# Reordering the per-unit preparation of a chunked complex-decay attention across five engines

## The edit

Work is put at other places in the streams, buffers are shared, and waits follow suit. The scratch `s4` of the ratio has one buffer for all units but unit 1, where it had two, and the ratio check writes its squares into the other scratch tile. ScalarE's `seed` goes from `i == 0` to `i == 1`, its `ratio_check` from `i == 1` to `i == 0`, and `sines` from the end of a unit to the step after. VectorE's `unit_check` goes from `i == 0` to `i == 1`, `ratio` from the end of `i == 1` to near the start of `i == 2`, and `place` ahead of the scan. GpSimd makes both sums of angles together, in another order of operands. `rank_rows` uses the bank of the phases and stands ahead of the transposes of the inputs on TensorE.

```diff
@@ -129,7 +129,7 @@
         stage_at = top[0]
         a_raw = [cols(take(ND), ND) for _ in range(2)]
         n_at = top[0]
-        s1, s2, s3, s4_even = [cols(take(ND), ND) for _ in range(4)]
+        s1, s2, s3, s4 = [cols(take(ND), ND) for _ in range(4)]
         body_at = top[0]
 
         def unit_rows(t):
@@ -144,8 +144,8 @@
         second_at = top[0]
         m2_f[1], w1_f[1], sn_f[1] = [cols(take(NW), NW) for _ in range(3)]
         a_second = [cols(second_at + x * ND, ND) for x in range(2)]
-        s3_second = cols(second_at + 2 * ND, ND)
-        assert second_at + 3 * ND <= top[0]
+        s3_second, s4_second = [cols(second_at + (2 + x) * ND, ND) for x in range(2)]
+        assert second_at + 4 * ND <= top[0]
         half_way = top[0]
         a2_flat = cols(take(NW), NW)
         th_sum = [cols(take(BANK), BANK) for _ in range(3)]
@@ -162,7 +162,6 @@
         late_end = top[0]
         p_end = cols(take(2 * G), 2 * G).rearrange("p (b i g) -> p b i g", b=2, i=K)
         fill_row = cols(take(XW), XW)
-        s4 = [s4_even, cols(take(ND), ND)]
         a2, th, qp, kp = [unit_rows(t) for t in (a2_flat, th_flat, q_flat, k_flat)]
         cp, w1u, sn, cs = [[unit_cols(t) for t in pair] for pair in (m2_f, w1_f, sn_f, cs_f)]
 
@@ -248,11 +247,10 @@
 
         A2_BANK, PH_BANK, Q_BANK, K_BANK, A_BANK, KV_BANK, Y_BANK = 0, 1, 2, 3, 4, 6, 7
         assert HP * RW <= BANK
-        RANK_BANK = KV_BANK
-        RANK_COL = HP * 2 * D
+        RANK_BANK = PH_BANK
+        RANK_COL = 0
         COUNT_COL = RANK_COL + CE
         OKAY_COL = COUNT_COL + E
-        assert OKAY_COL < BANK
 
         consts = sem("consts")
         a_loaded = [sem("a_loaded_0"), sem("a_loaded_1")]
@@ -398,7 +396,7 @@
 
         def ratio_of(m):
 
-            return s3_second if m == 1 else s3, s4[m % 2]
+            return (s3_second, s4_second) if m == 1 else (s3, s4)
 
         def prepared(k):
 
@@ -665,22 +663,20 @@
             def unit_th(i):
                 return th_flat[:, i * BANK:(i + 1) * BANK]
 
-            def first_sum(n):
+            def sum_angles(n):
                 pool.wait_ge(theta_done, n + 1)
                 if n:
                     pool.wait_ge(phase_done, K * n)
+                if n % 2 == 0:
+                    nc.gpsimd.tensor_tensor(th_sum[0], unit_th(0), unit_th(1), ALU.add).then_inc(sums_done, 1)
+                    if n + 1 < U:
+                        pool.wait_ge(sums_done, 2 * n + 1)
+                    nc.gpsimd.tensor_tensor(th_sum[1], th_sum[0], unit_th(2), ALU.add).then_inc(sums_done, 1)
+                else:
                     pool.wait_ge(sums_done, 2 * n)
-                before, i = (unit_th(1), 0) if n % 2 == 0 else (th_sum[1], 0)
-                nc.gpsimd.tensor_tensor(th_sum[0], before, unit_th(i), ALU.add).then_inc(sums_done, 1)
-
-            def second_sum(n):
-                pool.wait_ge(sums_done, 2 * n + 1)
-                at, i = (1, 2) if n % 2 == 0 else (2, 1)
-                nc.gpsimd.tensor_tensor(th_sum[at], th_sum[0], unit_th(i), ALU.add).then_inc(sums_done, 1)
-
-            def sum_angles(n):
-                first_sum(n)
-                second_sum(n)
+                    nc.gpsimd.tensor_tensor(th_sum[0], th_sum[1], unit_th(0), ALU.add).then_inc(sums_done, 1)
+                    pool.wait_ge(sums_done, 2 * n + 1)
+                    nc.gpsimd.tensor_tensor(th_sum[2], th_sum[0], unit_th(1), ALU.add).then_inc(sums_done, 1)
 
             def root_prod(n, i):
                 if i == 0:
@@ -732,8 +728,6 @@
                     tag_rows((k - PICKED - 1) // C)
                 if i == 2 and k >= PICKED + 2 and (k - PICKED - 2) % C == 0:
                     scatter_rows((k - PICKED - 2) // C, 0, K)
-                if i == 1 and n and p < U:
-                    ratio_seed(p)
                 if k == 0:
                     root_prod(0, 0)
                     ratio_seed(1)
@@ -742,20 +736,18 @@
                 elif i == 0 and n < U:
                     for x in range(K):
                         root_prod(n, x)
-                if k < K * U:
+                if i == 0 and k >= PICKED + 3 and (k - PICKED - 3) % C == 0:
+                    scatter_rows((k - PICKED - 3) // C, K, C)
+                if 0 <= k < K * U:
                     turn_q(n, i)
                 if k == 0:
                     sum_angles(1)
-                if i == 2 and p < U:
-                    first_sum(p)
-                if i == 0 and 0 < n < U - 1:
-                    second_sum(n + 1)
-                if i == 0 and k >= PICKED + 3 and (k - PICKED - 3) % C == 0:
-                    scatter_rows((k - PICKED - 3) // C, K, C)
                 if i == 0 and p < U:
                     add_squares(p)
-                if k == 1:
-                    ratio_seed(2)
+                if i == 1 and p < U:
+                    ratio_seed(p)
+                if i == 2 and p < U:
+                    sum_angles(p)
 
             add_squares(0)
             ratio_seed(0)
@@ -842,7 +834,7 @@
 
             def seed(m):
                 if m:
-                    act.wait_ge(ratio_done, m)
+                    act.wait_ge(r_checked, m)
                 t = ratio_of(m)[0]
                 if m == 1:
                     act.wait_ge(a_loaded[1], 16 * 2 * K)
@@ -867,6 +859,8 @@
             def whole_turns(n, i):
                 k0 = chunk_at(n, i)
                 act.wait_ge(phase_done, k0 + 1)
+                if n == 1:
+                    act.wait_ge(r_checked, 2)
                 if n >= 2:
                     act.wait_ge(qt_done, chunk_at(n - 2, i) + 1)
                     act.wait_ge(kt_done, chunk_at(n - 2, i) + 1)
@@ -906,9 +900,9 @@
                 S.activation(p_end[:, n % 2], cp[n % 2][:, :, :, P - 1], ACT.Copy, scale=-1.0).then_inc(pend_done, 1)
 
             def ratio_check(m):
-                act.wait_ge(theta_done, m + 1)
-                t = ratio_of(m)[1]
-                S.activation(t, t, ACT.Square).then_inc(sq_ratio, 1)
+                act.wait_ge(ratio_done, m + 1)
+                t, ratio_m = ratio_of(m)
+                S.activation(t, ratio_m, ACT.Square).then_inc(sq_ratio, 1)
                 act.wait_ge(sq_ratio, m + 1)
                 at = U * G + 2 * U + m
                 S.activation(t, t, ACT.Relu, bias=limit, accum_out=checks[:, at:at + 1]).then_inc(r_checked, 1)
@@ -976,20 +970,15 @@
                     rows_out(k - 2)
                 if i == 0:
                     if 0 < n < U:
+                        sines(n)
                         cosines(n)
                     if n < U:
                         logs()
                     if p < U:
                         squares(p)
-                    if n and p < U:
-                        seed(p)
-                if i == 1:
-                    if n and m < U:
-                        ratio_check(m)
-                    if n == 0:
-                        seed(p)
-                    if p < U:
-                        damp(p)
+                if i == 1 and p < U:
+                    seed(p)
+                    damp(p)
                 if i == 2:
                     if m < U:
                         seed_inv(m)
@@ -1006,10 +995,11 @@
                     rows_t(k - 1)
                     if (k - 1) % C < C - 1:
                         key_rows(k - 1)
-                if k == 0:
-                    ratio_check(1)
-                if i == 0 and n < U:
-                    prod_end(n)
+                if i == 0:
+                    if m < U:
+                        ratio_check(m)
+                    if n < U:
+                        prod_end(n)
                 if i == 1:
                     if k >= PICKED + 1 and (k - PICKED - 1) % C == 0:
                         exp_logits((k - PICKED - 1) // C)
@@ -1017,7 +1007,6 @@
                         seed_inv_log(m)
                 if i == 2 and m < U:
                     turn_abs(m)
-                    sines(m)
 
             logs()
             act.wait_ge(consts, 9)
@@ -1192,8 +1181,9 @@
 
             def unit_check(m):
                 dve.wait_ge(seed_done, 2 * m + 2)
-                if m >= 2:
-                    dve.wait_ge(r_checked, m - 1)
+                if m:
+                    dve.wait_ge(theta_done, m)
+                    dve.wait_ge(r_checked, m)
                 seed_m, ratio_m = ratio_of(m)
                 V.scalar_tensor_tensor(ratio_m, raw_a(m)[0], 1.0, seed_m, ALU.mult, ALU.mult,
                                        accum_out=checks[:, U * G + m:U * G + m + 1]).then_inc(unit_e, 1)
@@ -1390,8 +1380,8 @@
                         ends(a // K)
                 if i == 2 and k >= PICKED + 2 and (k - PICKED - 2) % C == 0:
                     weigh((k - PICKED - 2) // C)
-                if k == 2:
-                    ratio(2)
+                if i == 2 and p < U:
+                    ratio(p)
                 if 1 <= k <= K * U:
                     mask(k - 1)
                 if k >= 2 and (k - 2) % C < C - 1:
```

(22 more changed lines are left out.)

## The computation

```python
def _attn_ref(q, k, v, a_re, a_im):           # (4, 8, 768, 48) each
    mag = np.sqrt(a_re * a_re + a_im * a_im)
    scale = np.minimum(mag, 0.999) / (mag + 1e-06)
    a_re_n, a_im_n = (a_re * scale, a_im * scale)
    ...
    for t in range(S):
        new_re = ar * S_re - ai * S_im
        new_im = ar * S_im + ai * S_re
        kv = np.einsum('bhd,bhe->bhde', k[:, :, t], v[:, :, t])
        S_re, S_im = (new_re + kv, new_im)
        y[:, :, t] = np.einsum('bhd,bhde->bhe', q[:, :, t], S_re)

def _moe_ref(x, w_gate, w1, w2):              # x (3072, 384), w1 (8, 384, 1024)
    expert_idx = np.argmax(x @ w_gate, axis=1)
    ...
    for e in range(E):
        h = np.maximum(xe @ w1[e], 0.0)
        out[mask] = gate_w[mask, None] * (h @ w2[e])

def _moe2_ref(x, w1, w2, w3, w_out):
    return (((x @ w1) * (x @ w2)) @ w3) @ w_out
```

## Baseline

| what | value |
|---|---|
| median of three runs | 976.93 us |
| profiled execution, its own time | 976.55 us |
| its span | 974.8 us |
| PE busy | 916.3 us (94%) |
| VectorE (DVE) busy | 433.2 us (44%) |
| ScalarE (ACT) busy | 409.5 us (42%) |
| GpSimd (POOL) busy | 389.8 us (40%) |
| mean granted clock of TensorE, share of full speed | 0.988 |

### Profiler output for the unedited kernel

The page is one execution under the profiler, slowest core; times in us unless marked ns, Lnnn a source line. Parts: engine busy times, 40 slices in busy tenths (PEclk is TensorE's granted clock), DMA queues, the critical chain, the costliest instruction groups (busy, mean ns, idle before and its releaser), DMA issues.

```text
span 974.8 us, 17947 instructions
## 1 busy us (share of the span) xinstructions
PE 916.3 (94%) x6799; PEld 812.9 (83%) x6799; DVE 433.2 (44%) x705; ACT 409.5 (42%) x618; POOL 389.8 (40%) x230
## 2 busy tenths in 40 slices
PE   2889999989998999899999999989999999999996
PEld 2579988888887769799899999988888889898986
DVE  4978999999875412522222222222313130313130
ACT  5888988788572422322223222231313131313121
POOL 7648565765744346916527736600010101010101
PEclk9989999999999999999999999999999999999998
DMA  9615552552391376235244436101100101000000
GB/s 238 139 28 104 98 107 59 134 111 59 96 317 52 126 252 221 96 108 171 81 132 159 121 107 241 42 30 37 42 25 18 48 1 66 0 33 1 33 1 33
DMA packets 160151, 91.81 MB, mean 94 GB/s; under 512 B 128576, under 2 KB 152896, under 8 KB 160064
## 3 DMA queue, kind: packets, MB, share of 16 engines
q1 hardware_dynamic: 146912, 67.21, 25.8%
q10 hardware_dynamic: 10080, 13.89, 4.4%
q0 software_dynamic: 3072, 9.49, 2.5%
HBM read 71.77 MB, written 18.81 MB: 93 GB/s over the span
## 4 chain that ended last, share of the span: by engine, by line
PE 79%; DVE 9%; ACT 4%; issue 3%; POOL 3%; ACTq 0%; DVEq 0%; POOLq 0%
PE psum L1961 20%; PE psum L1898 13%; PE psum L1920 13%; PE psum L1973 10%; PE psum L427 8%; PE psum L1734 3%; PE psum L1801 3%; PE psum L1760 3%; PE psum L1752 1%; PE psum L1718 1%; PE psum L1771 1%; DVE arena L1268 1%; PE psum L1668 1%; DVE wfold_half L1607 1%; PE psum L1670 1%
## 5 line engine op out<-in xcount | busy, mean ns | idle before, releaser
L1961 PE MATMUL psum<-x2t,ring 128*128 128x512 f32 x864 | 197.1, 389 | 0.0
L1961 PEld LDWEIGHTS psum<-x2t,ring 128*128 128x128 f32 x864 | 162.1, 188 | 33.4
L427 PE MATMUL psum<-arena 128*128 128x128 f32 x925 | 128.0, 280 | 31.7 <-DVE arena L1191 19.1
L825 POOL DMA_INDIRECT out_dram<-arena x24 | 23.1, 962 | 319.4 <-ACT arena L1169 319.4
L427 PEld LDWEIGHTS psum<-arena 128*128 128x128 f32 x925 | 107.9, 144 | 45.7 <-POOL arena L654 19.0
L1898 PE MATMUL psum<-ring,f_xt 128*128 x558 | 137.3, 400 | 4.5 <-DVE f_xt L1581 4.5
L1920 PE MATMUL psum<-ring,f_ht 128*128 x744 | 137.1, 339 | 2.0 <-DVE f_ht L1587 2.0
L1920 PEld LDWEIGHTS psum<-ring,f_ht 128*128 128x128 f32 x744 | 128.1, 188 | 2.3 <-issue 2.3
L1898 PEld LDWEIGHTS psum<-ring,f_xt 128*128 128x128 f32 x558 | 103.7, 190 | 26.1 <-issue 4.9
L1622 DVE TENSOR_TENSOR ab_f<-psum,a_sb 128x512 f32<-128x512 f32 x48 | 33.2, 692 | 204.6 <-ACT a_sb L1159 204.6
L1973 PE MATMUL psum<-wfold_half,ab 128*128 128x384 f32 x576 | 102.8, 336 | 0.0
(11 more groups left out here) (178 smaller groups left out, 1349.7 us busy)
## 6 DMA issues: line engine op xcount, KB each, us to landing
stage<-in_moe_w_dram SPq DMA_DIRECT2D x16, 1536.0 KB, 7.2
y_dense<-arena ACTq DMA_DIRECT2D x31, 194.0 KB, 2.9
arena<-x_by_expert ACTq DMA_DIRECT2D x28, 194.0 KB, 2.5
arena<-y_dense SPq DMA_DIRECT2D x24, 194.0 KB, 3.7
arena<-in_a_re_dram SPq DMA_DIRECT2D x24, 192.0 KB, 3.8
arena<-in_a_im_dram SPq DMA_DIRECT2D x24, 192.0 KB, 3.9
arena<-in_q_dram SPq DMA_DIRECT2D x24, 192.0 KB, 2.7
arena<-in_k_dram SPq DMA_DIRECT2D x24, 192.0 KB, 3.6
```

The lines of the kernel that those rows point to most:

```text
L427: return nc.tensor.transpose(psum[:, bank, c0:c0 + P], src, ident)
L1961: last = mm(psum[:, bank + j % 2, :], m_half[m][x][:, kc, j * P:(j + 1) * P], x2t[y][:, kc, :], start=(kc == 0 and x + y == 0), stop=(kc = ...
```

## On the chip

Run time went up by 1.0%.

The kernel after took 989.08 us, median of four runs (987.39 to 989.72), against 977.98 us for the kernel before in the same comparison. The ratio, taken over more runs than these medians, is 1.0105, 95% interval 1.0086 to 1.0125: slower by about 10 us. The profiled executions differ by 8.4 us of span (983.2 against 974.8 us); that of the kernel after, with 984.87 us, is the shortest of its 22 runs on record, so it shows somewhat less than the usual difference.

What follows compares the result with a forecast made beforehand. The prediction took the attention stage as bound by three almost equally loaded engines, VectorE nearly full. From 976.9 us it took 5.5 gain, added 6 for the unit check and 1 for the rank matmuls: about 978 us, range 968 to 990.

Steps and rivals of the forecast that it cites:

- no clear change: Whole kernel: costs and gains nearly cancel, about 978 us; chance 0.37 of a time within 0.5%.
- its second case: Whole kernel: slower by over 0.5%, chance 0.36; within 0.5% had 0.37 and faster by over 0.5% had 0.27.
- VectorE paces the stage: Attention stage: three engines almost equally loaded, VectorE busy 24.37 and 24.57 of 25 us in two stretches.
- the unit check in the second chunk costs: VectorE, attention: 1450 ns check joins the clip in the second chunk; 1 to 1.5 us for each of five units, 5 to 7 us.
- 4 to 7 us of gain from ScalarE's waits: Attention: moved sines and seed shorten VectorE's and PE's waits, GpSimd squares come sooner; 1 to 1.5 us a unit gained.
- PE's 2.2 us for ScalarE's copy: First chunk of the unit: the seed leaves it, where PE waited 2.2 us for the copy behind; part of the gain.
- The rank matmuls: PE, before the inputs are transposed: wait for pick and turn, up to 1 us in three places, mostly hidden; cost 1 to 2 us.
- The strongest way to the other side, 987 us,: Attention: tighter chain of seed, check, GpSimd product and ratio on single buffers makes VectorE wait some 1.5 us more a unit.

## Review

### Why the kernel became slower, and what the prediction missed

**The main cause.** The change puts VectorE's unit check right ahead of the clip, and with it the GpSimd product that the check releases. (The clip limits the magnitudes, in two VectorE instructions; neither it nor the product needs the other.) The product then runs (2.6 us of work) while VectorE wants to do the second instruction of the clip, and the clip waits for it: 3.68 us instead of 1.36 us, in each of five units, in the chunk where VectorE has most to do. Over the attention that instruction went from 12.8 us to 24.4 us for the same count. With the unit check and its product alone moved in the kernel before, the time rose by 0.84% (0.59 to 1.09) of the 1.05% that the whole change costs, and the instruction took 24.4 us there too. With the product done by VectorE itself in the kernel after, which is 1.36 us more work in that chunk, the ratio fell from 1.0105 to 1.0056, and the instruction took 1.36 us again. The check's own 1.33 us a unit, now in the fullest chunk, come on top of the wait of 2.3 us. Where the check was moved without the collision, VectorE also had the product to do, so what the check costs by itself is argued from the lengths of the instructions and not measured.

**What the rule is here.** The VectorE instructions that took longer beside a GpSimd instruction (the clip, the inverse, a 128x48 comparison of the routing that took 2.7 us) read SBUF alone; the mask and the turns, which read one operand from PSUM, kept to 680 ns on average beside the same GpSimd work. When the product was held back until the clip had begun, the clip kept its 1.36 us and the product grew from 2.6 to 3.8 us. So here whoever started first went through. The Trainium skill, page "SBUF — State Buffer", section "Who interferes with whom", states this as an exclusive lock on a pair of ports that VectorE and GpSimd share: a VectorE instruction with two SBUF inputs contends with a GpSimd instruction that reads SBUF, as does one in a two-port mode, and there whoever issues first blocks the other for the whole instruction. The traces agree: 3.68 us in one order, 3.81 us in the other.

**The second cause.** The change puts three indirect DMA issues of GpSimd (3.8 us) ahead of the turned queries of the same step. PE waited 5.4 us for turned queries instead of 1.3 us. With this order alone undone, the kernel took 985.03 us, 1.0074 (1.0053 to 1.0095) instead of 1.0105, about 3 us. Undone in the kernel with the product on VectorE, it brought 1.0056 (1.0030 to 1.0082) to 1.0009 (0.9990 to 1.0028), or 978.99 us, where the intervals are apart. With both causes taken away nothing measurable is left of the slowdown.

**Point by point.** The prediction was 978 us, range 968 to 990, no clear change likeliest (0.37), slower 0.36. The measured 989.08 us lies just inside the range, and slower by over 0.5% was its second case. That the range holds it is owed to its width of 22 us: neither of the two main causes stands in the prediction.

- *Right: VectorE paces the stage, and the unit check in the second chunk costs.* The stretches with the clip, from the mask of the second chunk's step to that of the third's, grew by 12.7 us over five units. VectorE waited for nothing in them, and waited 8.0 us instead of 1.8 in the stretches from the first chunk's mask to the second's, from which the check was taken (both worked out from the traces).
- *Too small: this cost was put at 5 to 7 us, from 1.45 us of work a unit.* Moved together with its product it cost 0.84%, 8 us. The sum held the work and not the product that moves along with it, for which the clip waits 2.3 us a unit, 11.6 us in five. The work as such was priced about right. With both causes undone, VectorE had the unit check and even the product in that chunk, 2.7 us a unit or 13.5 us more than before, and 4.3 us of older collisions less; the stretches with the clip were 8.0 us longer, nearly the difference. The others were 2.6 and 2.3 us shorter, and the kernel came to 1.0009. So without the two causes a cost and gains of the predicted kind do nearly cancel; which parts of the change make the gains was not tried one by one, and half of them lies where an older collision of the inverse ended.
- *Wrong: 4 to 7 us of gain from ScalarE's waits.* With the sines alone moved the ratio was 1.0006 (0.9992 to 1.0019). More than half of the 9.9 us that VectorE waited for whole turns was one wait of 5.5 us at the start of the stage, and 2.5 us another at its end; both stayed in every kernel of the study. A total was taken for a sum of equal waits, one for each unit. In the kernel after the total was even 19.7 us; 8.7 us of it are three waits at the end of first chunks, where VectorE now had less to do. PE's 2.2 us for ScalarE's copy did go; what the seed's new place gives was not tried alone.
- *Missing: the order on GpSimd.* GpSimd is busy for 40% of the span, and the scatters were not in the sum at all; they cost 3 us. The rank matmuls, put at 1 to 2 us, were not tried alone; they are part of a rest that measured nothing in sum.
- *The strongest way to the other side, 987 us,* had nearly the right time and named the chain of seed, check, product and ratio, but in it VectorE was to wait at the ratio. The ratio waited 0.0 us in the kernel after. It was the clip, which needs nothing from that chain, that stood still. The nearness of its time is luck.

**What the change did give.** In the kernel before, GpSimd collided with other VectorE instructions: the clip's first instruction took 4.41 us once, with 0.75 us of work, and the inverse's first took 4.05 us where 1.82 us is its median. The new order ended these: 4.3 and 4.2 us less busy, less 1.9 us more in the inverse's second instruction. The first of them ended with the unit check's move alone too (0.75 us there); the inverse's stayed there (4.05 and 3.76 us) and ended only with the whole change, in whose stretch it is 2.1 us shorter. That fits the whole change costing only about 2 us more than the unit check alone, in spite of the scatters' 3 us; it was not tested by a run of its own.

**What stays open.** The mask of the last step came 20.0 us after that of the last but two in the profiled execution of the kernel after, and 22.8 to 23.9 us in those of all other kernels of the study, also in those with the same order there. It is some 3 us in single executions, with small gaps in which PE waited for its own issue; what makes them was not tried.

### What to carry to other kernels

A small instruction moved on VectorE takes with it what it releases: look at which GpSimd instruction will now run beside which VectorE instruction that reads SBUF alone, and add the time for which the one will hold the other up. In the table of lines, compare an instruction's mean with its shortest time (1827 against 1359 ns, and 1614 against 752 ns, stood in the kernel before): a mean well above it was a collision already there, and the schedule decides where it falls. The prediction took both means for work. A total of waits says little until one knows how many there are and how long the longest is.

### What the runs showed of the hardware

- A VectorE instruction that is held stays held over several GpSimd instructions in a row. In the kernel before, VectorE's 0.75 us instruction began at 197.65 us, and GpSimd went through the rest of one product and two more before it was done:

```profile
197.65 4.41 DVE L1186 TENSOR_SCALAR arena<-arena 128x1152 f32<-128x1152 f32 x1 [1.81 <-ACT arena L855]
```

```profile
196.36 2.63 POOL L663 TENSOR_TENSOR arena<-arena 128x1152 f32<-128x1152 f32 x1
198.94 1.27 POOL L699 TENSOR_TENSOR arena<-arena 128x512 f32<-128x512 f32 x1
200.17 1.26 POOL L700 TENSOR_TENSOR arena<-arena 128x512 f32<-128x512 f32 x1
```

  GpSimd was done at 201.43 us and VectorE at 202.06. It did not get in between the GpSimd instructions. The inverse's first instruction did the same in that kernel: it began at 175.09 us and took 4.05 us, while GpSimd was busy without a gap from 173.79 to 177.52 us.
- The waiting is counted as busy time of the engine that waits. VectorE's 438.9 us of the kernel after hold at least 11 us in which it did nothing; no view of waits shows them.
